# Clustered attention and two MLPs on one core: the attention's loop over heads written out

## The edit

The hardware loop over heads 4 to 11 is gone; all 19 passes (-3 to 15) are written out in every engine's program, with the waits' numbers as constants. The work, its order on each engine, the tiles and the semaphores are the same.

```diff
         def heads(eng, main):
-            for h in range(-3, NX):
-                main(h, h % 2, h % NX)
-            with eng.Fori(1, BH // NX - 1) as i:
-                for x in range(NX):
-                    main(i * NX + x, x % 2, x)
-            for h in range(BH - NX, BH):
+            for h in range(-3, BH):
                 main(h, h % 2, h % NX)
```

## The program it belongs to

```python
# q, k, v: (2, 8, 768, 64) f32: 16 heads in all; centroids: (8, 16, 64)
q_assign = np.argmax(np.einsum('bhsd,hcd->bhsc', q_n, c_n), axis=-1)
k_assign = np.argmax(np.einsum('bhsd,hcd->bhsc', k_n, c_n), axis=-1)
mask = q_assign[:, :, :, None] == k_assign[:, :, None, :]
scores = np.where(mask, scale * np.matmul(q, k.transpose(0, 1, 3, 2)), -1000000000.0)
scores = scores - np.max(scores, axis=-1, keepdims=True)
attn = np.exp(scores)
attn = attn / (np.sum(attn, axis=-1, keepdims=True) + 1e-09)
x = np.matmul(attn, v)                       # then (1536 tokens, 512)
x = (silu(xn @ w_gate) * (xn @ w_val)) @ w_out        # xn: x by its RMS; d_ff 1536
h = np.maximum(x @ w_in, 0.0)                         # d_ff 2048
out = (s * (h * h) + b) @ w_out
```

## Baseline

| | |
|---|---|
| time, median of 3 runs | 907.37 us (904.29 to 911.59) |
| the profiled execution, its span | 914.6 us |
| instructions | 14656 |
| PE busy | 869.6 us (95%) |
| DVE busy | 584.1 us (64%) |
| ACT busy | 325.4 us (36%) |
| POOL busy | 85.3 us (9%) |

### Its profile

The page is one execution under the profiler, slowest core; times in us unless marked ns, Lnnn a source line. Parts: engine busy times, 40 slices in busy tenths (PEclk is TensorE's granted clock), DMA queues, the critical chain, the costliest instruction groups (busy, mean ns, idle before and its releaser), DMA issues.

```text
span 914.6 us, 14656 instructions
## 1 busy us (share of the span) xinstructions
PE 869.6 (95%) x4497; PEld 746.6 (82%) x4497; DVE 584.1 (64%) x1150; ACT 325.4 (36%) x576; POOL 85.3 (9%) x97
## 2 busy tenths in 40 slices
PE   1799999989999999999999999999999999999997
PEld 0589889879899897888788888887888888878886
DVE  5865665766878766544676665555866654557664
ACT  2233333443544455222333342223433332233332
POOL 5322222222322200000000000000000000000000
PEclk9986776997999999999999999999999999999999
DMA  5643333453454221232222343222223333222221
GB/s 132 157 93 78 80 79 79 85 116 78 87 104 88 52 79 45 94 103 80 70 93 93 121 155 113 82 79 69 92 100 111 136 125 103 92 67 95 92 92 57
DMA packets 72951, 85.58 MB, mean 94 GB/s; under 512 B 43632, under 2 KB 43728, under 8 KB 72912
## 3 DMA queue, kind: packets, MB, share of 16 engines
q1 hardware_dynamic: 72912, 85.13, 33.3%
HBM read 69.27 MB, written 3.15 MB: 79 GB/s over the span
## 4 chain that ended last, share of the span: by engine, by line
PE 88%; DVE 5%; issue 5%; ACT 0%; DVEq 0%; POOL 0%; DMA 0%; SPq 0%; ACTq 0%; POOLq 0%
PE psum L845 13%; PE psum L963 7%; PE psum L969 7%; PE psum L964 7%; PE psum L893 5%; PE psum L981 5%; PE psum L998 5%; PE psum L982 5%; PE psum L987 5%; PE psum L999 5%; PE psum L1003 5%; PE psum L908 4%; PE psum L909 4%; PE psum L942 3%; PE psum L947 3%
## 5 line engine op out<-in xcount | busy, mean ns | idle before, releaser
L845 PEld LDWEIGHTS psum<-v_rows,p_all 128*128 128x128 f32 x1152 | 172.8, 213 | 5.6 <-issue 3.7
L845 PE MATMUL psum<-v_rows,p_all 128*128 128x65 f32 x1152 | 168.9, 288 | 0.0
L480 ACT ACTIVATE p_all<-psum 128x384 f32<-128x384 f32 x192 | 93.8, 488 | 183.7 <-PE psum L909 182.2
L631 DVE TENSOR_REDUCE m_half<-psum 128x1 f32<-128x384 f32 x192 | 100.7, 552 | 61.9 <-PE psum L893 56.5
L963 PE MATMUL psum<-qkx,wi_hi 128*128 128x512 f32 x288 | 112.5, 391 | 0.0
L964 PE MATMUL psum<-qkx,wi_lo 128*128 128x512 f32 x288 | 112.1, 389 | 0.0
L763 DVE TENSOR_TENSOR raw_a<-gated,psum 128x512 f32<-128x512 f32 x36 | 24.8, 688 | 124.5 <-ACT gated L520 124.5
L893 PE MATMUL psum<-qkx 128*128 128x384 f32 x192 | 77.4, 461 | 26.9 <-DVE m_half L631 17.3
L451 ACT ACTIVATE wo_hi<-wo_raw 128x512 fp32r<-128x512 f32 x84 | 53.1, 632 | 107.2 <-PE psum L1003 67.4
L789 DVE TENSOR_TENSOR raw_a<-gated 128x512 f32<-128x512 f32 x48 | 33.2, 692 | 71.6 <-ACT gated L542 71.6
L908 PE MATMUL psum<-qkx 128*128 128x384 f32 x192 | 78.9, 411 | 0.0
(11 more groups left out here) (113 smaller groups left out, 1385.0 us busy)
## 6 DMA issues: line engine op xcount, KB each, us to landing
wo_raw<-w_dram SPq DMA_DIRECT2D x84, 256.0 KB, 3.1
wi_raw<-w_dram SPq DMA_DIRECT2D x36, 512.0 KB, 3.6
wi_raw<-w_dram SPq DMA_DIRECT2D x48, 256.0 KB, 2.7
raw_a<-qk_dram SPq DMA_DIRECT2D x16, 384.0 KB, 4.7
raw_qk<-q_k_dram SPq DMA_DIRECT2D x16, 384.0 KB, 4.5
v_rows<-v_dram SPq DMA_DIRECT2D x16, 192.0 KB, 4.5
qkx<-rows_t SPq DMA_DIRECT2D x64, 48.0 KB, 2.1
qy<-qkx SPq DMA_DIRECT2D x16, 192.0 KB, 2.5
```

The source lines that it names most:

```text
L631: d.tensor_reduce(m_half[:, t // 2, t % 2:t % 2 + 1], ps_max[t % NM], AX.X, ALU.max).then_inc(max_taken, 1)
L845: last = t.matmul(ps_pv[e][:, j, 0:VW], p_all[u % NP_][:, q], v_rows[x][:, kt, :], start=(kt == 0 and j == 0), stop=False, skip_group_chec ...
```

## Expected

TensorE was taken to bound the attention. 907.4 us plus 24.4 us for the eight unrolled heads gave 931.8, lowered to 929 in case one or two heads escape; 8 times in 10 between 888 and 943 us.

## Measured

Slower: a run takes 3.1% more time than it did.

With the loop written out the kernel takes 933.67 us (median of 4 runs, 930.04 to 937.00), the kernel before beside it 909.48 us. The ratio is 1.0307 (95% interval 1.024 to 1.0373): 3.1% slower, though 713 instructions fewer ran (13943 instead of 14656).

A forecast was written before the change was run, and what follows sets the result against it.

The forecast's parts named there:

- a race between two engines: Attention heads: straight-line VectorE's q_hot starts after GpSimd's k_lo, taking 1.55 us instead of 0.25; TensorE idles about 1.65 us.
- the mean of heads 1 to 3: Heads 4 to 11 unrolled: 68.10 / 3 = 22.7 us each, 181.6 us instead of 157.20, so 24.4 us more.
- The register arithmetic: Behind the waits on all engines: said to lie on the path and be removed by the change; no size of its own.
- The jump back: The loop's one jump, VectorE standing still 4.78 us: on the path, removed, already left out of the 24.4 us more.
- The way to the other side: Rival: unrolled heads all run like head 12, 133.6 us, 23.6 less, ending at 884 us; faster by over 1%: 0.22.

## Review

### Why the prediction was right, and where its sum was off

**The outcome and its cause.** The forecast was 929 us, slower, because written-out heads would lose a race between two engines; 933.67 us was measured. The main cause is that race. VectorE's q_hot (a comparison on the cluster rows, 0.25 us alone) and GpSimd's k_lo (1.8 us) don't run side by side: a q_hot that starts second ends only with k_lo. Both wait for the same GpSimd instruction, and that one waits for VectorE. Written out, VectorE runs ahead and so starts GpSimd early, but then has to wait for one of TensorE's maxima (0.71 us instead of 0.27), and comes to q_hot about 0.4 us after k_lo has started, while in the loop it came just before it (0.07 us in head 6). It then loses 1.3 us on q_hot, beside the 1.6 us on the next instruction, k_pen, that it mostly lost in the loop too; TensorE idles 1.65 us for the late maximum, and its clock falls in most heads. Shown by: with one more wait, k_lo behind q_hot, the fully written-out kernel took 861.51 us, 72 us less (k_pen went free with it, so not all of this is q_hot's); with VectorE alone written out it took 933.49 us, with all engines but VectorE 907.12 us; and with the loop kept and VectorE made 0.34 us later in its heads, 943.01 us.

The Trainium skill has this rule, "SBUF — State Buffer", section "SBUF: two separate sides": VectorE in a two-port mode and GpSimd share one pair of ports as an exclusive lock; whichever starts first keeps it for its whole instruction. The traces agree: q_hot started at 142.87 and ended at 144.43, k_lo ran from 142.49 to 144.30; a transpose beside k_lo kept its 0.37 us. That q_hot runs in such a mode, and that it is the ports and not something else that the two share, is not shown here.

**Idle time and clock.** Over heads 1 to 12 the kernel after needs 258.30 us and the one with the wait 191.96. TensorE was busy 239.88 us of the first stretch and all of the second, so of the 66.3 us lost, 18.4 are idle time and 47.9 are the same matmuls at a lower granted clock (0.81 against 1.00, a mix of the levels 1.2 and 2.4 GHz). In the kernel after, eleven of the heads 1 to 12 have a gap of about 1.65 us in TensorE's work, and in nine of these the clock then fell; in heads 5 and 9 it didn't. Head 5 stayed at 1.00 and took 18.38 us, head 6 had 0.84 and took 21.08. The pattern is regular: heads 4 to 7 took 19.7, 18.4, 21.1 and 22.7 us, and heads 8 to 11 the same within 0.2 us. What decides it from head to head wasn't tried.

**The sum's mis-sized terms.** The forecast gave each unrolled head the mean of heads 1 to 3, 22.7 us, and so +24.4 us for heads 4 to 11. They took 20.5 us each (163.91 / 8): +6.7 us. That is the mis-sized term. Head 1 alone took 26.8 us, at a granted clock of 0.61, while heads 4 to 11 of the kernel after lie between 18.4 us at 1.00 and 22.7 at 0.77. Nor had the loop heads won throughout: before, head 4 had lost the race (26.7 us), and heads 7 and 8 paid for the jump (22.0 and 20.7). Another 12.1 us came from heads 12 and 13, which the forecast left out because their code doesn't change. But their predecessors do: head 12 had kept the loop's order of VectorE and GpSimd for one more head, and lost it (q_hot 1.56 us instead of 0.25; 26.4 us instead of 16.7). The direction was understood; that the sum landed is luck: in the profiled executions 17.7 us too much for heads 4 to 11 stand against 13.3 us left out elsewhere.

**The register arithmetic.** The forecast put the arithmetic behind the loop's waits on the path, so that its removal would be a gain. It is not: with the race taken away a loop head took 16.02 us and a written-out head 15.97. What VectorE's loop code did was to make VectorE late enough for the better order; that it was the arithmetic in it, and not something else in the loop's code, is not shown.

**The jump back.** The forecast counted the jump, with its 4.78 us of idle VectorE, as a gain of the change. That was right in kind, and worth more: with the race taken away it cost 9.9 us, 5.8 of them by the clock that fell after TensorE's wait. The Trainium skill, "Runtime: NRT & Kernel Launch", section "Instruction fetch mechanics", says that a taken branch out of the fetched pages stops the engine until its target is loaded, and that kernels prefer unrolling for it. That VectorE stood still for 4.0 to 5.1 us at the jump fits that, though no run here shows that it was loading instructions; by that rule alone this change would have been a gain, and 9.7 us (871.24 against 861.51) is what it is once the race is gone.

**The way to the other side.** The forecast's rival was that all written-out heads would run like head 12 before, at full clock in 16.70 us each. Without the added wait none did; with it they took 16.0.

### What to carry to other kernels

When VectorE and GpSimd work on SBUF side by side, look in the timeline for a short VectorE instruction that takes longer than elsewhere and ends just when a GpSimd one does; if which of the two comes first hangs on a tenth of a microsecond, fix the order with a semaphore, or a harmless edit can move the time. Before a loop is written out for its jump, ask which engine gets ahead and what it will then meet. And when a kernel's own runs scatter (900.70 to 931.59 us in 13 runs of the loop kernel here, 861.05 to 862.19 in four of the written-out one with the order fixed), the scatter can itself be a sign of such a race.

### What the runs showed of the hardware that was not expected

An instruction of 0.34 us on an engine that isn't the bottleneck cost about 3.6 us a head (29 us over eight heads), since it changed an order. Most of the price of TensorE's stalls was paid after them: of 66.3 us lost over twelve heads, 18.4 were the stalls and 47.9 the slower clock that followed. At the jump back VectorE stood still, with no wait that the profile shows, for 4.78 us in the kernel before, 4.80 with VectorE alone looped, 4.02 with the added wait, and 5.10 with the added 0.34 us instruction, each time ahead of the first m_half after the jump.
